# Three stages on one core: the first chunk's chain reordered, a 64x64 turn moved to VectorE, late loads paced, expert batches of 480 slots, nested overflow tests

### What does this kernel compute?

```python
for t in range(S):                               # attention, k normalised
    y[:, :, t] = einsum('bhd,bhde->bhe', q[:, :, t], state)
    v_old = einsum('bhde,bhd->bhe', state, kt)
    state = state + bt * einsum('bhd,bhe->bhde', kt, vt - v_old)
...
xn = x / rms * rms_g                             # dense layer, 384 -> 1536 -> 384
x = (silu(xn @ w_gate) * (xn @ w_val)) @ w_out
...
e_idx = argmax(x @ w_gate2, axis=1)              # experts, 384 -> 1024 -> 384
for e in range(8):
    mask = e_idx == e
    out[mask] = gate_w[mask] * eom[mask, e] * (relu(x[mask] @ w1[e]) @ w2[e])
```

### Which lines change?

- First chunk: loads in another order and in halves, the constants in two parts (the masks later), ScalarE's root ahead of its presets, GpSimd's scaling of v behind both scalings CM, VectorE's presets of US and of the negative identity moved into the first chunk, and the next chunk's reduction, coefficients and first masks moved back.
- In every chunk, T of level 0 is not a second set of 16 matmuls per half and a ScalarE copy, but a VectorE transpose of Tt (turn).
- Loads for the dense layer are issued in four steps over chunks 9 and 10, not in one; the ninth weight part of that layer is split one place later within its step.
- Expert batches hold 480 slots (4 tiles of 120 rows), not 512 (4 of 128); the next batch is prepared after step 6, not 5.
- The tests for further batches are nested, so the first that fails ends them; before, a loop made all of them (5; there would now be 6).
- In the last expert batch the last three steps of ops are done for tiles 0 and 1, then for tiles 2 and 3.

The core of the diff:

```diff
+        for h in range(2): load_k(0, h)
+        load_beta(0)
+        sp.dma_start(cst[:, 0:3*C], consts[:, 0:3*C]).then_inc(const_in, 16)
+        for h, done in enumerate((kq_first, kq_in[0])):
+            for g in range(2):
+                sp.dma_start(KQ[home[g], 0, g, 0, units(h)], k_feat[0, g][:, units(h)]).then_inc(done, 16)
+                if h == g == 0: sp.wait_ge(kq_clear, 1)
+                sp.dma_start(KQ[home[g], 0, g, 1, units(h)], q_feat[0, g][:, units(h)]).then_inc(done, 16)
+        for h in range(2): load_k(1, h)
+        load_beta(1)
+        sp.dma_start(cst[:, 3*C:NCONST], consts[:, 3*C:NCONST]).then_inc(masks_in, 16)
+        for g in range(2): load_kf(1, g)
+        for g in range(2): load_q(1, g)
         for n in range(2):
-            for h in range(2): load_k(n, h)
-            load_beta(n)
-            for g in range(2): load_kf(n, g)
-            for g in range(2): load_q(n, g)
-            if n == 0: sp.dma_start(cst[:], consts).then_inc(const_in, 16)
             for h in range(2): load_v(n, h)
...
-            if n == NCH - 3: next(late)
+            if NCH - 3 <= n < NCH - 1:
+                for l in (1, 4):
+                    sp.wait_ge(tt_mm[0], n * NL + l)
+                    next(late)
...
-        def prepare(n, b, rnd):
-
+        def scales(n, b):
+
+            if I(n, 1): pool.wait_ge(const_in, 16)
             pool.wait_ge(coef_done, n + 1)
             if not I(n, 1): pool.wait_ge(lo_done[1], n * 2)
             for h in range(2):
                 if not I(n, 1): pool.wait_ge(a_done[h], n * 2)
                 pool.tensor_tensor(CM[h][:], coef[:, b, units(h)].unsqueeze(2).to_broadcast([128, HP, C]), lower.unsqueeze(1).to_broadcast([128, HP, C]), ALU.mult).then_inc(cm_done[h], 1)
+        def values(n, b, rnd):
             pool.wait_ge(v_in[b], rnd * 32 + 32)
-            pool.tensor_tensor(vraw[:, b], vraw[:, b], norm[:].unsqueeze(2).to_broadcast([128, NP, D]), ALU.mult).then_inc(vn_done, 1)
+            pool.tensor_tensor(vraw[:, b], vraw[:, b], norm[:, n % 2].unsqueeze(2).to_broadcast([128, NP, D]), ALU.mult).then_inc(vn_done, 1)
...
-        prepare(0, 0, 0)
+        scales(0, 0)
         square(1, 1, 0)
         for h in range(2): low(0, 0, h)
-        prepare(1, 1, 0)
+        scales(1, 1)
+        values(0, 0, 0)
+        values(1, 1, 0)
         def body(n, b, rnd, par):
             if left(n, 2): square(n + 2, *at(b, rnd, 2))
             if left(n, 1):
                 for h in range(2): low(n + 1, 1 - par, h)
-            if left(n, 2): prepare(n + 2, *at(b, rnd, 2))
+            if left(n, 2):
+                scales(n + 2, at(b, rnd, 2)[0])
+                values(n + 2, *at(b, rnd, 2))
...
+        root(0)
         act.wait_ge(const_in, 16)
-        for h in range(2): preset(V[h][:, 0])
-        root(0)
-        for l in range(1, NL + 1):
+        for l in range(NL - 1):
             for h in range(2): preset(V[h][:, l])
+        act.wait_ge(hl_clear, 4)
+        for h in range(2):
+            high(0, 0, h)
+            preset(V[h][:, NL - 1])
+        for h in range(2): preset(V[h][:, NL])
         for h in range(2): preset(E[h][:])
-        act.wait_ge(hl_clear, 4)
-        for h in range(2): high(0, 0, h)
         root(1)
         def body(n, b, rnd, par):
             m, bm = n - 1, (b - 1) % NBUF
             chain = not I(n, 1); more = left(n, 1)
-            for h in range(2):
-                tt_copy(n, 0, h); t_copy(n, 0, h)
+            for h in range(2): tt_copy(n, 0, h)
...
+        def turn(n, h):
+
+            dve.wait_ge(tt_cp[h], n * NL + 1)
+            dve.wait_ge(c_mm[h], n)
+            dve.transpose(T[h][:], Tt[h][:]).then_inc(turn_done[h], 1)
...
         square_sums(0); coefs(0, 0)
-        for h in range(2):
-            dve.memset(US[h][:, 0], 0.0).then_inc(us_clear, 1)
-            dve.memset(US[h][GAP, 1:NBUF, 1], 0.0).then_inc(us_clear, 1)
+        dve.wait_ge(const_in, 16)
+        dve.tensor_copy(eye16[:], eye64).then_inc(const16, 1)
         for h in range(2):
             for q in range(2): matrix(0, 0, h, q)
+        dve.wait_ge(masks_in, 16)
+        for h in range(2): start(0, h)
         square_sums(1)
-        for h in range(2): start(0, h)
-        coefs(1, 1)
...
-            if more:
+            if not chain: coefs(1, 1)
+            elif more:
                 for q in range(2): matrix(n + 1, nb, 0, q)
-            for h in range(2): grow(n, 1, h)
+            for h in range(2):
+                turn(n, h)
+                grow(n, 1, h)
+            if not chain:
+                for q in range(2): matrix(1, nb, 0, q)
+                dve.tensor_scalar(nid16[:], ident, -1.0, None, ALU.mult).then_inc(const16, 1)
             if more: matrix(n + 1, nb, 1, 0)
...
+            if not chain:
+                for h in range(2):
+                    dve.memset(US[h][:, 0], 0.0).then_inc(us_clear, 1)
+                    dve.memset(US[h][GAP, 1:NBUF, 1], 0.0).then_inc(us_clear, 1)
...
             if l == 0:
                 pe.wait_ge(t0_done[h], n + 1)
+            elif l == 1:
+                pe.wait_ge(turn_done[h], n + 1)
                 pe.wait_ge(t1_done[h], n)
             else:
-                pe.wait_ge(t_cp[h], n * NL + l)
+                pe.wait_ge(t_cp[h], n * (NL - 1) + l - 1)
             old = T0[h] if l == 0 else T[h]
             blocks(pb[h], old, V[h][:, l + 1]).then_inc(tt_mm[h], 1)
-            blocks(pa[h], V[h][:, l + 1], old).then_inc(t_mm[h], 1)
+            if l > 0: blocks(pa[h], V[h][:, l + 1], old).then_inc(t_mm[h], 1)
...
-TW = 512; CAP = TW
-FT2 = F2 // 128; AT = 5; NTILE = NT // 128
+TW = 480; CAP = TW; TP = TW // TT
+FT2 = F2 // 128; AT = 6; NTILE = NT // 128
 NL2 = 2 * NE; DL = DM + NL2
 NOVF = max(((NT - CAP * k - k) // TW + k) for k in range(1, NE) if NT - CAP * k - k >= 0)
-NWIN = NT // TW
-NSLOT = NE * NT
+NWIN = -(-NT // TW); NSL = NWIN * TW
+NSLOT = NE * NSL
...
+    h2h = place("h2h", [128, 3, TW], Map.ACTS, F32R); h2l = place("h2l", [128, 3, TW], Map.ACTS + 6144, F32R)
+    def place2(n, f): return 2 if I(n, NE) and n == NE - 1 and f == FT2 - 1 else f % 2
...
-        with eng.Fori(0, NOVF) as w:
+        def further(w):
+
+            if w == NOVF: return
             with eng.If(active > w):
                 ready(w + NE, 0, w + NE // 2, None, w)
                 products(w + NE, 0, w + NE // 2, lambda **k: None)
+                further(w + 1)
+        further(0)
...
-        for k in range(2): load_part(sp, raw, w_in, weights, k)
-        for k in range(2): sp.dma_start(woT[k][:], w_out_t[k*128:(k+1)*128]).then_inc(wot_in, 16)
-        yield
+        for k in range(2):
+            sp.dma_start(woT[k][:], w_out_t[k*128:(k+1)*128]).then_inc(wot_in, 16)
+            yield
+        for k in range(2):
+            load_part(sp, raw, w_in, weights, k)
+            yield
...
-        def outp2(n, par, f):
+        def outp2(n, par, f, tiles=range(TT)):
             pe.wait_ge(hl2_done, n * FT2 + f + 1)
-            for j in range(TT):
+            for j in tiles:
                 if f == 0 and not I(n, 1): pe.wait_ge(y_done, n * TT)
                 for i, (Hm, W) in enumerate(((h2h, W2h), (h2h, W2l), (h2l, W2h))):
-                    mm = pe.matmul(ops[:, j, 0:DM], Hm[:, f % 2, j*128:(j+1)*128], W[par][:, KT*F2+f*DM:KT*F2+(f+1)*DM], start=(f == 0 and i == 0), stop=(f == FT2-1 and i == 2))
+                    mm = pe.matmul(ops[0:TP, j, 0:DM], Hm[:, place2(n, f), j*TP:(j+1)*TP], W[par][:, KT*F2+f*DM:KT*F2+(f+1)*DM], start=(f == 0 and i == 0), stop=(f == FT2-1 and i == 2))
                 if f == FT2 - 1: mm.then_inc(o2_mm, 1)
...
-                        mm = pe.matmul(vps[:, f % 2], W[par][:, k*F2+f*128:k*F2+(f+1)*128], X[:, par, k], start=(k == 0 and i == 0), stop=(k == KT-1 and i == 2))
+                        mm = pe.matmul(vps[:, f % 2, 0:TW], W[par][:, k*F2+f*128:k*F2+(f+1)*128], X[:, par, k], start=(k == 0 and i == 0), stop=(k == KT-1 and i == 2))
                 mm.then_inc(h2_mm, 1)
-                if f > 0: outp2(n, par, f - 1)
+                last = I(n, NE) and n == NE - 1
+                if 0 < f and not (last and f > FT2 - 3): outp2(n, par, f - 1)
                 if f == AT: nxt()
-            outp2(n, par, FT2 - 1)
+            if last:
+                for tiles in ((0, 1), (2, 3)):
+                    for f in (FT2 - 3, FT2 - 2): outp2(n, par, f, tiles)
+                    outp2(n, par, FT2 - 1, tiles)
+            else: outp2(n, par, FT2 - 1)
```

More of the change, by code:

```diff
@@ L74, in attention @@
     KQ = place("KQ", [128, NBUF, 2, 2, NP, C], Map.WG)
-    ksq = place("ksq", [128, NP, D], Map.WO + 8192); kss = sb("kss", [128, NP]); knorm = sb("knorm", [128, NP]); norm = sb("norm", [128, NP]); kinv = sb("kinv", [128, NP]); brinv = sb("brinv", [128, NP])
+    ksq = place("ksq", [128, NP, D], Map.WO + 8192); kss = sb("kss", [128, NP]); knorm = sb("knorm", [128, NP]); norm = sb("norm", [128, 2, NP]); kinv = sb("kinv", [128, NP]); brinv = sb("brinv", [128, NP])
```

(73 more changed lines are left out.)

### What does the profiler show before the change?

The page is one execution under the profiler, slowest core; times in us unless marked ns, Lnnn a source line. Parts: engine busy times, 40 slices in busy tenths (PEclk is TensorE's granted clock), DMA queues, the critical chain, the costliest instruction groups (busy, mean ns, idle before and its releaser), DMA issues.

```text
span 1157.4 us, 30585 instructions
## 1 busy us (share of the span) xinstructions
PE 1050.6 (91%) x13328; PEld 937.1 (81%) x13328; DVE 595.9 (51%) x1095; ACT 432.0 (37%) x725; POOL 368.8 (32%) x322
## 2 busy tenths in 40 slices
PE   3888898998999899999999999999439999999995
PEld 3788787887898688888888888888428898888884
DVE  6778787886774525426235244253414544444421
ACT  4656665655655422222213222223113333224320
POOL 5433343342232222331422423313331334234221
PEclk9989999998989999999999999999759999999998
DMA  6222332334234203100100100000043442234100
GB/s 177 72 73 73 79 86 73 79 85 144 54 94 132 62 21 136 20 8 28 28 28 8 21 28 1 1 28 1 28 159 114 158 155 89 87 136 160 52 16 25
DMA packets 41458, 81.56 MB, mean 70 GB/s; under 512 B 9239, under 2 KB 29479, under 8 KB 41313
## 3 DMA queue, kind: packets, MB, share of 16 engines
q1 hardware_dynamic: 36464, 68.60, 20.2%
q0 software_dynamic: 4864, 11.04, 2.7%
HBM read 65.43 MB, written 15.95 MB: 70 GB/s over the span
## 4 chain that ended last, share of the span: by engine, by line
PE 84%; issue 5%; DVE 3%; DMA 3%; ACT 2%; POOL 1%; SPq 1%; POOLq 0%; DVEq 0%
PE ops L1065 12%; PE gps L1049 12%; PE vps L1049 12%; PE vps L1129 12%; PE ops L1119 11%; PE gps L419 3%; PE vps L409 3%; PE ops L405 3%; PE vps L405 3%; PE ops L492 2%; PE ops L475 2%; PE ops L466 2%; PE ops L483 1%; PE vps L452 1%; PE gps L1112 1%
## 5 line engine op out<-in xcount | busy, mean ns | idle before, releaser
L763 POOL TENSOR_TENSOR hl<-hf,hh 128x512 fp32r<-128x512 f32 x72 | 97.2, 1349 | 311.2 <-ACT hh L842 311.2
L1049 PE MATMUL vps<-XT,WG 128*128 128x512 f32 x648 | 160.5, 392 | 4.0 <-DVE xt L886 4.0
L1049 PE MATMUL gps<-XT,WG 128*128 128x512 f32 x648 | 162.6, 395 | 1.6 <-POOL XT L752 1.6
L1049 PEld LDWEIGHTS vps<-XT,WG 128*128 128x128 f32 x648 | 122.6, 189 | 30.1 <-issue 4.4
L1049 PEld LDWEIGHTS gps<-XT,WG 128*128 128x128 f32 x648 | 119.4, 188 | 23.1 <-POOL XT L752 1.7
L975 DVE TENSOR_TENSOR gs<-gps,sig 128x512 f32<-128x512 f32 x72 | 49.7, 691 | 161.8 <-ACT sig L835 161.8
L1065 PE MATMUL ops<-WO,hh 128*128 128x400 f32 x576 | 117.4, 345 | 3.0 <-POOL hl L763 3.0
L1065 PEld LDWEIGHTS ops<-WO,hh 128*128 128x128 f32 x576 | 105.4, 188 | 9.9 <-POOL hl L763 4.5
L241 ACT ACTIVATE Tt<-vps 128x512 f16<-128x512 f32 x120 | 71.6, 597 | 110.6 <-PE vps L405 107.6
L842 ACT ACTIVATE hh<-hf 128x512 fp32r<-128x512 f32 x72 | 45.5, 632 | 162.9 <-DVE hf L979 162.9
L1030 DVE SCALAR_TENSOR_TENSOR h2l<-vps,h2h 128x512 fp32r<-128x512 f32 x64 | 44.2, 691 | 114.3 <-ACT h2h L869 114.3
(11 more groups left out here) (155 smaller groups left out, 1999.8 us busy)
## 6 DMA issues: line engine op xcount, KB each, us to landing
raw<-in_w_experts SPq DMA_DIRECT2D x32, 768.0 KB, 5.9
kvraw<-in_k SPq DMA_DIRECT2D x24, 192.0 KB, 2.4
KQ<-in_k_feat SPq DMA_DIRECT2D x24, 192.0 KB, 3.0
KQ<-in_q_feat SPq DMA_DIRECT2D x24, 192.0 KB, 3.5
kvraw<-in_v SPq DMA_DIRECT2D x24, 192.0 KB, 2.7
x<-Y SPq DMA_DIRECT2D x48, 96.0 KB, 2.3
xr<-x SPq DMA_DIRECT2D x24, 192.0 KB, 2.5
x<-yo SPq DMA_DIRECT2D x6, 768.0 KB, 3.5
```

The source lines that it names most:

```text
L763: pool.tensor_tensor(hl[:, f % 2], hf[:, f % 2], hh[:, f % 2], ALU.subtract).then_inc(hl_done, 1)
L1049: mm = pe.matmul(out, WG[:, f // 4, 2 * lo + which, k*512+(f%4)*128:k*512+(f%4+1)*128], X[:, par, k], start=(k == 0 and i == 0), stop=(k = ...
```

### How long did it take before?

| what | before |
| --- | --- |
| time, median of 3 runs | 1156.16 us (1155.49 to 1161.14) |
| the profiled execution's time | 1159.3 us |
| its span | 1157.4 us |
| TensorE busy in the span | 1050.6 us (91%) |
| VectorE / ScalarE / GpSimd busy | 595.9 / 432.0 / 368.8 us |
| share of the chain that ended last on TensorE | 84% |
| TensorE's longest wait: first expert batch's gather | 28.4 us |

### What was predicted before the run?

TensorE was taken to bound the kernel except in the first chunk, at level 0 of each chunk and in the tail. Terms: 7 + 3 + 8 - 1 + 3 = 20 us, predicting 1136 us, range 1127 to 1146.

### What happened to the run time?

Run time went down by 2.4%.

| what | before | after |
| --- | --- | --- |
| time, median of 4 runs each | 1156.25 us (1155.49 to 1161.14) | 1130.13 us (1126.58 to 1131.53) |
| ratio | | 0.9761, 95% interval 0.9724 to 0.9797 |
| profiled execution, span | 1157.4 us | 1126.8 us |
| TensorE busy | 1050.6 us (91%) | 1041.2 us (92%) |
| VectorE / ScalarE / GpSimd busy | 595.9 / 432.0 / 368.8 us | 609.7 / 415.1 / 383.1 us |

The kernel is 26 us (2.4%) faster, inside the stated range. The two profiled executions lie 30.6 us apart, since the one of before was one of the longer ones of its kernel and the one of after one of the shorter.

What follows compares the result with a forecast made beforehand.

Steps and rivals of the forecast that it cites:

- The turn: Level 0 of each chunk, T by a VectorE transpose: gain 3 us over twelve chunks, uncertain either way.
- the price: Per chunk and half, TensorE gains about 0.25 us without the 16 matmuls; VectorE may give part of it back.
- The first chunk: At the start, reordering brings CM some 4 us and the masking about 6 us earlier: gain 7 us.
- The batches of 480 slots: Expert batches: 480 columns save 14 ns in each of 576 products, 8 us; preparing one step later may cost 1 us.
- The reading by columns: Expert products of 512 and 384 columns both go by columns, about 0.45 ns each; the 384-column products keep their time.
- The feared further batch: An expert with 481 to 512 tokens needs one: about 35 us and 20 us of loads, ending near 1190 us; slower 0.05.
- The tail: At the end, two scatters hidden save about 2 us; one test for five loop turns may give 1 us more.

### Why was the prediction right, and which terms of it were not?

The forecast was 1136 us, 20 us faster, and 26 us were measured. The direction and the range held, but a term of 7 us did not come and the largest gain had been put at 3 us, so that the total fell this near is in part luck.

**The turn, forecast at 3 us, is the largest part: 8 to 12 us.** The turn replaces a second set of 16 matmuls and a ScalarE copy, per chunk and half of the heads, by a VectorE transpose. With that set and copy put back alone in the changed kernel, the time went from 0.9786 to 0.9889 of the kernel before: 12 us, and by the two intervals some 6 to 18. Ten kernels were profiled, five without the turn and five with it. Of their chunks 2 to 10, those that ran wholly at the full clock took 25.3 us on average without it (34 chunks) and 24.6 with it (43): 0.74 us less (95% interval 0.4 to 1.1), which makes 8 us over the eleven chunks behind the first.

The step that failed is the price: the forecast counted the matmul time, 0.25 us for each of 24 sets, and took off something for VectorE. It left out that TensorE stood idle there for nothing that the profile's waits show. Over the eleven chunks such waits come to 19.9 to 26.8 us in the five kernels without the turn (22.3 on average) and to 10.7 to 15.8 in the five with it (13.0). What VectorE's transposes cost is small: its share rises to 54.84 of 60 us, and TensorE's visible waits on it by some 1 to 3 us.

The traces' packets tell what TensorE waits for there: its own program. That program comes in packets of 16,384 bytes on an instruction queue, q8, in the median about 4.0 us apart in these chunks. All 205 such waits of over 0.35 us in the ten traces end 1.2 to 1.8 us after one of these packets has landed. The longest of the kernel before ended at 272.17 us; it had begun at 268.60, and its packet did not start until 270.01. The turn takes out 384 matmuls and as many weight loads, and the queue carries three packets less (64 bytes for each of these 768 instructions), before and after:

```profile
q8 instruction: 105, 1.72, 0.6%
```

```profile
q8 instruction: 102, 1.67, 0.6%
```

The first count is that of all five kernels without the turn, the second that of all five with it. Two things stay open. In the kernels without the turn only some 4 us of these waits lie in the sets that go; why those in the sets that stay shrink too is not shown, though fewer instructions to load in the same stretch would do it. And the turn added alone to the kernel before measured 0.3% (0 to 0.6%), not 1.0%, though the trace of that run has the short chunks (282.1 us).

**The first chunk, forecast at 7 us, brings nothing.** The chain itself got shorter as forecast: CM 4.4 us earlier, the first level product 8.4 us, the end of the chunk 6.3 us. The step that failed is that this stays. The presets of US were moved to the end of the chunk, in front of the next chunk's first masks on VectorE; TensorE waits 2.06 us for them and 2.59 us for the refinement's E, which VectorE writes behind them and the masks, is busy 1.48 of 5 us, and then runs 10 us at a granted clock of 0.61 (third figure from the end). In the changed kernel:

```profile
41.88 1.48 PE L498 MATMUL ops<-US,KQ 48*64 48x48 f32 x32 [2.06 <-DVE US L417]
45.95 0.63 PE L434 MATMUL ops<-E,T 64*64 64x64 f16 x16 [2.59 <-DVE E L360]
```

```profile
40.00:45.00 5.00, 1.48 (x32) 1.34 (x32) 4.54 (x9) 0.00 (x0) 0.00 (x0) 0.75 0.10 34
45.00:55.00 10.00, 9.05 (x202) 8.42 (x204) 7.91 (x17) 1.70 (x4) 4.90 (x4) 0.61 0.14 38
```

So chunk 1 takes 32.7 us in the changed kernel where it took 26.6, and ends at 70.9 us where it ended at 71.1. With the old order put back in the changed kernel the time was 0.9793, against 0.9786, a difference that is uncertain by some 7 us either way; with the new order added alone to the kernel before it was 0.4% slower (0.1 to 0.7%), at a mean granted clock of 0.960 against 0.969.

**The batches of 480 slots, forecast at 8 us less 1 us, are worth 7 us.** Added alone to the kernel before they measured 0.9940 (0.9912 to 0.9968), 7 us. The reading by columns was right for the products that lost columns (nine in 1.97 us for 2.08). The 384-column products, with 120 rows for 128, take 1 to 2 ns more each; the gather in front of the first batch is some 2 us shorter. The feared further batch, for an expert with more than 480 tokens, did not come: the line of the vps products has 3 x 192 matmuls, eight batches. So no run shows what it would cost.

**The ninth weight part, not priced, is worth 4 us.** The diff moves the splitting of that part behind the copy (xt) of the next block's inputs on VectorE. The lines of the vps products of the dense layer (last field: idle time before them and its releaser), before and after:

```profile
L1049 PE MATMUL vps<-XT,WG 128*128 128x512 f32 x648 | 160.5, 392 | 4.0 <-DVE xt L886 4.0
```

```profile
L1091 PE MATMUL vps<-XT,WG 128*128 128x512 f32 x648 | 159.0, 390 | 0.2 <-DVE xt L927 0.2
```

This wait is 4.0 us in all five profiled kernels with the old place and 0.2 in all five with the new one, and the dense layer is 467.9 to 471.6 us in the former, 464.0 to 464.9 in the latter. It was not tried by itself. The 4.0 us stood in the page before, as a wait of TensorE for the copy that the split stood in front of.

**The tail, forecast at 3 us, gave 2.2.** From the last scatter to the end it is 8.2 us before and 7.5 after (8.8 in the kernel before with batches of 480 slots, whose loop makes six tests). That the rest comes from the two scatters that now run beside the last products is argued; neither part was tried by itself.

**The paced loads, not priced, are not settled.** Without them the changed kernel was 3 us slower, with overlapping intervals (0.9815 against 0.9786); added alone to the kernel before they made it 0.7% slower.

Together: 8 to 12 (turn) + 7 (slots, with the gather) + 4 (weight part) + 2 (tail) + 0 (first chunk) = 21 to 25 us, for 26 measured. The total came out near the forecast because a term of 7 that did not come and gains of 5 to 9 and 4 that were not seen partly made up for each other.

### What carries over to other kernels?

Before removing instructions from the engine that bounds a stage, add up its waits in that stage, those with no visible cause too, and look whether these end behind packets of the instruction queue: here they shrank by 9 us on average, where the forecast put the whole gain at 3. Work that is moved out of an exposed start must land where its engine has room, and ahead of nothing that the bounding engine waits for; compare the time at the end of the next stage, not at the end of the one that was shortened. A part that is tried alone can even change its sign in company, as the paced loads may have done, so measure the whole without it as well.

### What did the runs show of the hardware?

The granted clock fell behind idle stretches: in the changed kernel TensorE was busy 1.48 of 5 us from 40 to 45 us, and the clock was 0.61 in the next 10 and 1.00 from 55 to 70 us. The Trainium skill, in "TensorE: Matmul & The Clock Gate", part 1 on the clock gate, says that an idle array goes to half rate and a busy one comes back; this stretch agrees. Another stretch does not fit that sentence. Busy time of the changed kernel, run again, in its last chunk (clock third from the end):

```profile
300.00:310.00 10.00, 10.00 (x214) 9.61 (x212) 8.11 (x12) 5.54 (x11) 5.70 (x2) 0.67 0.39 130
310.00:320.00 10.00, 10.00 (x152) 9.65 (x150) 6.30 (x12) 2.68 (x7) 1.27 (x1) 0.50 0.25 80
320.00:330.00 10.00, 10.00 (x148) 9.42 (x144) 1.38 (x2) 2.61 (x5) 0.00 (x0) 0.50 0.01 2
```

TensorE counts as busy all the time, with the router's 16-column products among others, and still has half the clock, 1.2 of 2.4 GHz, for 20 us; that last chunk took 42.1 us against 31.8 in the other execution. What brings this on is not shown. The 35 executions of the kernel before on one chip took 1147 to 1165 us at mean granted clocks of 0.977 to 0.960, and a straight line through them gives 0.9 us for each 0.001 of clock; so a gain of a few microseconds in a stage can only be read with the clock beside it.

TensorE can wait for its own program in the middle of a run of matmuls. In the kernel before, the profile puts 26.8 us of the eleven chunks behind the first down to waits for nothing that it shows, and each such wait of over 0.35 us ends 1.2 to 1.8 us after a 16,384-byte packet of the instruction queue has landed.
